# Attention, routed experts and a gated feed-forward block on one core: a split mask load, unused first products, later routing tables, and another order at the last stage's entry and group borders

## The chip, the cores and the metric

The kernel runs on one core of a Trainium2 chip. The metric is the device time of a whole execution in microseconds (us). Engines are called TensorE (PE, with its weight loads PEld), VectorE (DVE), ScalarE (ACT), GpSimd (POOL) and SyncE (SP, which here only issues DMAs).

## What is computed

Three parts in a row, all float32: attention with a plain or a dilated window of 32 keys, a layer of 8 experts of which each token takes its best two, and a gated feed-forward layer.

```
q, k, v: (4, 8, 576, 64)
scores = q @ k.T / 8, masked (heads 0-3: window 32; heads 4-7: window 32 at every 4th position), softmax, @ v
x (2304, 512); noisy = x @ w_gate + log1p(exp(x @ w_noise)) * noise; top 2 of 8, softmax of the two
out[token] += weight * (relu(x @ w1[e]) @ w2[e])        # w1 512x1024, w2 1024x512
g = x @ w_gate; (g * sigmoid(g) * (x @ w_val)) @ w_out  # 512x1536, 1536x512
```

## The kernel before

**Attention** runs in 24 steps of 96 queries and 8 heads (lines 465 to 540 on TensorE, `step`). A step `t` of TensorE makes the scores of tile `t` (L474), turns the probabilities of tile `t-1` (L486), turns x of tile `t-2` (L500), multiplies the probabilities of `t-1` with v (L511) and makes the router's logits of `t-2` (L533). VectorE scales and masks the scores (L752), takes the maximum of each row (L759) and normalizes (L769 to L775); ScalarE takes the exponentials (L1008) and copies the turned tiles (L1016, L1022). Steps 0 to 3 and the last ones are written out, steps 4 to 15 are a loop. x goes to memory by three DMAs of SP in step `t` for tile `t-3` (L409, L417), and VectorE reuses the buffer behind a wait for them (`x_out`).

**The start.** SP issues, in this order: k and q of tile 0, all masks (`cm`, 96 x 3072 bf16, L374), k and q of tile 1, the constants `cfs` (they hold the identity that the turns multiply with), v of tile 0, the router's weights `wgate`, v of tile 1, and four tables of the routing (`cbf`, noise, `crs`, `chs`). VectorE waits for the whole mask (`mask_in`) ahead of its first scores; TensorE waits for `cfs` and `wgate` together (`const_in`, 32) in step 1, behind the scores and ahead of the turns. GpSimd splits the experts' weights into a high and a low part for three products in place of one (L1161, L1163), from the first moment on.

**Routing and experts.** Behind the attention VectorE works out each token's place, GpSimd gathers tiles of 128 tokens, and TensorE runs 43 tiles through two layers (L566 to L568, L597 to L601).

**The last stage** has 6 groups of 384 tokens. A group is 12 blocks of 128 hidden columns, numbered (m, s) with m from 0 to 5 and s 0 or 1. `gate_val(n, m, s)` makes both input products of a block (24 instructions, L696 to L698); ScalarE (L1107), VectorE (L952, L954), ScalarE (L1111) and VectorE (L959) make the hidden block of them, split in a high part (`hb[:, s, 0]`) and a rest (`hb[:, s, 1]`); `project(n, m, s)` multiplies it on (9 instructions, L714 to L716). The order on TensorE is hand-written:

```
gate_val(n, 0, 0); gate_val(n, 0, 1)
for m in range(5):
    for s in range(2):
        project(n, m, s); gate_val(n, m + 1, s)
turn_x2(n + 1, 0..2)          # L679
project(n, 5, 0); project(n, 5, 1)
```

`turn_x2` turns the next group's x into PSUM (bank 3, and banks 0 and 1, which `gate_val` uses also); ScalarE rounds it into `xin[:, 0]` (`lead_x2`, L1101), VectorE stores what is left into `xin[:, 1]` (`rest_x2`, L946). The first `gate_val` of a group waits for all three rests (`f_xlo`), since its products go high x, rest of x, high x again for each of the four column blocks. At the entry into the stage ScalarE first copies the last expert tile (L1069) and issues its store (L1071).

## Time and profile before

| what | us |
| --- | --- |
| median of 3 runs (1144.14 to 1144.84) | 1144.77 |
| the profiled execution | 1144.84 |
| its span, first to last instruction | 1143.0 |
| TensorE busy | 1117.4 (98%) |
| VectorE, ScalarE, GpSimd busy | 406.9, 289.9, 477.6 |
| attention, routing, experts, last stage begin at about | 4, 118, 142, 672 |

Busy shares tell which engine is full. Where TensorE stands still, or runs slowly while it is busy, is read from its own rows: start times of like instructions, idle time in brackets with what ended it, and the granted clock of a stretch.

### The profile page before, as it was taken

The page shows a single profiled execution, that of the slowest core. Times are in us where ns is not written, and L with a number is a line of the kernel's source. Part 1 is how long each engine was busy: PE and PEld are TensorE (multiplying, and loading weights), DVE is VectorE, ACT ScalarE, POOL GpSimd, SP SyncE. Part 2 cuts the span into 40 slices and gives each one's busy share as a digit, 9 for nine tenths or more (in the row PEclk, how much of TensorE's full clock was granted, in tenths as well). Part 3 has the DMA queues.
Part 4 walks back from the last instruction along what each step waited for, and adds up shares of the span by engine and source line. Part 5 has one row for each costly group of instructions (what it writes and reads, how often), then busy time and mean ns, then how long its engine had stood idle before and what let it go on. Part 6 is the DMA issues. An engine that isn't in the chain of part 4 may idle for free.

```text
span 1143.0 us, 19487 instructions
## 1 busy us (share of the span) xinstructions
PE 1117.4 (98%) x6412; PEld 974.1 (85%) x6413; DVE 406.9 (36%) x717; ACT 289.9 (25%) x659; POOL 477.6 (42%) x331
## 2 busy tenths in 40 slices
PE   7999799999999999999999989999999999999998
PEld 6998588888888888888888879999999999999997
DVE  5888632222222222222222234332423323323322
ACT  5888212112112112112111123221221211211212
POOL 5875123688939393948967248220010200200000
PEclk9999899999999999999999999999999999999999
DMA  8988258777424242423434214020020200200000
GB/s 274 305 292 266 73 176 294 246 242 230 155 73 138 83 133 96 136 94 119 138 110 138 92 56 129 1 84 1 7 76 0 81 2 0 83 0 0 28 1 28
DMA packets 62882, 127.97 MB, mean 112 GB/s; under 512 B 11104, under 2 KB 22880, under 8 KB 62848
## 3 DMA queue, kind: packets, MB, share of 16 engines
q0 software_dynamic: 18128, 64.42, 18.4%
q1 hardware_dynamic: 32768, 41.34, 10.8%
q10 hardware_dynamic: 11952, 21.76, 5.4%
q8 instruction: 21, 0.34, 0.1%
q14 instruction: 13, 0.11, 0.0%
HBM read 94.17 MB, written 33.33 MB: 112 GB/s over the span
## 4 chain that ended last, share of the span: by engine, by line
PE 94%; DVE 3%; ACT 1%; DMA 1%; issue 1%; SPq 0%; ACTq 0%; DVEq 0%
PE bank L566 15%; PE bank L568 14%; PE bank L567 14%; PE bank L696 4%; PE bank L697 4%; PE bank L698 4%; PE wide L698 4%; PE wide L697 4%; PE wide L696 4%; PE wide L714 3%; PE wide L511 3%; PE wide L716 3%; PE wide L715 3%; PE wide L636 2%; PE bank L474 2%; PE wide L486 1%
## 5 line engine op out<-in xcount | busy, mean ns | idle before, releaser
L1161 POOL TENSOR_TENSOR wts<-stage,cfs 128x1024 fp32r<-128x1024 f32 x82 | 156.1, 1903 | 118.6 <-PE bank L568 106.8
L1163 POOL TENSOR_TENSOR wts<-stage,wts 128x1024 fp32r<-128x1024 f32 x82 | 197.3, 2406 | 6.4
L911 DVE TENSOR_TENSOR hid<-wide,hid 128x512 fp32r<-128x512 f32 x86 | 59.5, 692 | 263.2 <-ACT hid L1062 263.2
L566 PE MATMUL bank<-wts,hid 128*128 x344 | 139.5, 406 | 0.5 <-issue 0.5
L1242 POOL DMA_INDIRECT rest<-ysort,posi x36 | 34.9, 971 | 247.4 <-PE bank L679 237.7
L566 PE MATMUL bank<-wts,xin 128*128 x336 | 137.0, 408 | 0.0
L568 PE MATMUL bank<-wts,hid 128*128 x344 | 136.4, 396 | 0.0
L567 PE MATMUL bank<-wts,hid 128*128 x344 | 135.4, 393 | 0.0
L1062 ACT CAST hid<-wide 128x512 fp32r<-128x512 f32 x86 | 50.4, 586 | 331.4 <-PE wide L636 307.6
L568 PE MATMUL bank<-wts,xin 128*128 x336 | 132.6, 395 | 0.0
L567 PE MATMUL bank<-wts,xin 128*128 x336 | 131.8, 392 | 0.0
L696 PE MATMUL bank<-xin,wts 128*128 128x384 f32 x288 | 98.3, 341 | 2.7 <-DVE xin L946 2.7
L919 DVE TENSOR_SCALAR rest<-bank 128x512 f32<-128x512 f32 x86 | 59.4, 691 | 116.1 <-PE bank L568 112.1
L697 PE MATMUL bank<-xin,wts 128*128 128x384 f32 x288 | 98.3, 341 | 0.0
L698 PE MATMUL bank<-xin,wts 128*128 128x384 f32 x288 | 98.1, 341 | 0.0
L698 PE MATMUL wide<-xin,wts 128*128 128x384 f32 x288 | 97.3, 338 | 0.0
L697 PE MATMUL wide<-xin,wts 128*128 128x384 f32 x288 | 97.3, 338 | 0.0
L696 PE MATMUL wide<-xin,wts 128*128 128x384 f32 x288 | 97.2, 338 | 0.0
L568 PEld LDWEIGHTS bank<-wts,hid 128*128 128x128 f32 x344 | 64.6, 188 | 15.8
L568 PEld LDWEIGHTS bank<-wts,xin 128*128 128x128 f32 x336 | 63.1, 188 | 16.0
L567 PEld LDWEIGHTS bank<-wts,hid 128*128 128x128 f32 x344 | 64.8, 188 | 13.9
L566 PEld LDWEIGHTS bank<-wts,hid 128*128 128x128 f32 x344 | 64.6, 188 | 13.9 <-issue 0.7
(142 smaller groups left out, 1873.5 us busy)
## 6 DMA issues: line engine op xcount, KB each, us to landing
stage<-wexp POOLq DMA_DIRECT2D x64, 512.0 KB, 3.9
ysort<-rest ACTq DMA_DIRECT2D x43, 256.0 KB, 2.0
xsort<-rest SPq DMA_DIRECT2D x40, 256.0 KB, 3.3
rest<-xsort ACTq DMA_DIRECT2D x40, 256.0 KB
stage<-wffn POOLq DMA_DIRECT2D x18, 512.0 KB, 3.9
arena<-vt SPq DMA_DIRECT2D x24, 260.0 KB, 4.2
arena<-kt SPq DMA_DIRECT2D x24, 256.0 KB, 3.2
arena<-qt SPq DMA_DIRECT2D x24, 192.0 KB, 4.7
```

Source lines behind the costliest of these rows:

```text
L566: pe.matmul(dst, lhs[:, 0, c, :], w_hi_at, start=first, stop=False)
L567: pe.matmul(dst, lhs[:, 0, c, :], w_lo_at, start=False, stop=False)
L568: return pe.matmul(dst, lhs[:, 1, c, :], w_hi_at, start=False, stop=last)
L696: pe.matmul(dst[:, 0:GN], hi, xin[:, 0, c, :], start=(c == 0), stop=False)
L697: pe.matmul(dst[:, 0:GN], hi, xin[:, 1, c, :], start=False, stop=False)
L698: mm = pe.matmul(dst[:, 0:GN], lo, xin[:, 0, c, :], start=False, stop=(c == DC - 1))
L911: nc.vector.tensor_tensor(hT[:, 1, cs, :], wide[0][:, half, :].rearrange("p (c i) -> p c i", c=4), hT[:, 0, cs, :].bitcast(F32), ALU.subtr ...
L919: nc.vector.tensor_scalar(h_sb[:, 512 * j:512 * (j + 1)], bank[j][:], 0.0, None, ALU.max).then_inc(m_relu, 1)
L1062: nc.scalar.copy(hT[:, 0, 4 * half:4 * half + 4, :], wide[0][:, half, :].rearrange("p (c i) -> p c i", c=4)).then_inc(m_hhi, 1)
L1161: nc.gpsimd.tensor_tensor(hi, stage[u][:], cvec(K_ONE, 1).to_broadcast([P, CH]), ALU.mult).then_inc(w_hi, 1)
L1163: nc.gpsimd.tensor_tensor(lo, stage[u][:], hi.bitcast(F32), ALU.subtract).then_inc(w_lo, 1)
L1242: nc.gpsimd.indirect_dma_start(out=dst[i % GT], out_offset=None, in_=ysort, in_offset=bass.IndirectOffsetOnAxis(ap=posi[:, k, i:i + 1], ax ...
```

## The change

- The mask is loaded in two pieces: tile 0's part (96 x 512) where the whole stood, the other five parts behind v of tile 0. VectorE waits for the second in step 1 (`masks_in`).
- `wgate` is loaded in step 0 behind k and q of tile 2, with a semaphore of its own that TensorE waits for in step 2. In step 1 it waits for `cfs` alone.
- The four routing tables are loaded in steps 16 to 19, behind k and q and ahead of the stores of x.
- TensorE runs products of 256 columns on a tile of ones whose result nobody reads: 12 ahead of step 0's scores, 8 ahead of step 1's and 3 behind them. VectorE's first instruction writes that tile.
- GpSimd loads its first weights behind step 1's scores, not behind q and k of tile 0.
- Group 0's x is turned into banks that `gate_val` doesn't use; its first `gate_val` makes all products with the rounded x first, and waits for the rest behind them.
- SP stores the last expert tile, not ScalarE.
- In each group `gate_val(5, 1)` goes ahead of `project(4, 1)`, and the turns of the next x go behind `project(4, 1)`. ScalarE waits for that projection (`f_h_read`) before it overwrites `hb[:, 1, 0]`.

The diff, without the semaphores' names and the room for the tile of ones:

```diff
@@ -234,10 +235,17 @@
         ps_x2 = [bank[3], bank[0], bank[1]]
+        ps_x2_first = [bank[3][:], wide[1][:, 0, :], wide[1][:, 1, :]]
+        def x2_bank(n, k):
+            return ps_x2_first[k] if isinstance(n, int) and n == 0 else ps_x2[k][:]
...
@@ -369,19 +378,31 @@
+            first_mask = slice(0, PAIRS * P)
+            other_masks = slice(PAIRS * P, TPB * PAIRS * P)
             load_k(0, 0)
             load_q(0, 0)
-            sp.dma_start(masks, cm).then_inc(mask_in, 16)
+            sp.dma_start(masks[:, first_mask], cm[:, first_mask]).then_inc(mask_in, 16)
             load_k(1, 1)
...
             load_v(0, 0)
-            sp.dma_start(wgate[:], wgn).then_inc(const_in, 16)
+            sp.dma_start(masks[:, other_masks], cm[:, other_masks]).then_inc(masks_in, 16)
             load_v(1, 1)
-            sp.dma_start(cbf[:], cb).then_inc(r_const, 16)
-            sp.dma_start(noise_sb, noise).then_inc(r_const, 16)
-            sp.dma_start(crs, cr).then_inc(r_const, 16)
-            sp.dma_start(chs, ch).then_inc(r_const, 16)
+            unrolled = first + loops * TPB
+            def load_routing_table(t):
+                if t == unrolled:
+                    sp.dma_start(cbf[:], cb).then_inc(r_const, 16)
+                elif t == unrolled + 1:
+                    sp.dma_start(noise_sb, noise).then_inc(r_const, 16)
+                elif t == unrolled + 2:
+                    sp.dma_start(crs, cr).then_inc(r_const, 16)
+                elif t == unrolled + 3:
+                    sp.dma_start(chs, ch).then_inc(r_const, 16)
             rows = xrows.rearrange("(i p) c -> p i c", p=P)
@@ -403,6 +424,10 @@
                     load_q(t + 2, u)
+                if isinstance(t, int) and t == 0:
+                    sp.dma_start(wgate[:], wgn).then_inc(gate_in, 16)
+                if isinstance(t, int):
+                    load_routing_table(t)
                 if exists(t - 3):
@@ -441,6 +466,9 @@
+            sp.wait_ge(m_ycopied, MT)
+            sp.dma_start(ysort[bass.ds((MT - 1) * P, P), :], y_sb).then_inc(y_out, 16)
             with sp.Fori(0, GROUPS) as n:
@@ -455,6 +483,11 @@
+            def keep_warm_first(n):
+                for _ in range(n):
+                    pe.matmul(wide[1][:, 0, 0:CB], dummy[:, 0:P], dummy, start=True, stop=True)
             def to_rows(lo, hi):
@@ -464,6 +497,11 @@
                 t = 2 * j + u
+                if isinstance(t, int) and t == 0:
+                    pe.wait_ge(dummy_made, 1)
+                    keep_warm_first(12)
+                if isinstance(t, int) and t == 1:
+                    keep_warm_first(8)
                 if exists(t):
@@ -476,7 +514,10 @@
                 if isinstance(t, int) and t == 1:
-                    pe.wait_ge(const_in, 32)
+                    keep_warm_first(3)
+                    pe.wait_ge(const_in, 16)
+                if isinstance(t, int) and t == 2:
+                    pe.wait_ge(gate_in, 16)
                 def turn_probs(s):
@@ -676,7 +717,7 @@
                 for c in range(DC):
-                    mm = pe.transpose(ps_x2[k][:, c * P:(c + 1) * P].bitcast(F32R), ya_r[k][:, c * P:(c + 1) * P], ident_r[:])
+                    mm = pe.transpose(x2_bank(n, k)[:, c * P:(c + 1) * P].bitcast(F32R), ya_r[k][:, c * P:(c + 1) * P], ident_r[:])
                 mm.then_inc(f_xturned, 1)
@@ -698,6 +739,22 @@
+            def gate_val_first():
+                pe.wait_ge(w_lo, before + 2)
+                pe.wait_ge(f_xhi, GT)
+                for w, dst in enumerate((ps_g[0], ps_v[0])):
+                    for c in range(DC):
+                        a = 2 * CH * w + c * P
+                        pe.matmul(dst[:, 0:GN], wts[:, a:a + P], xin[:, 0, c, :], start=(c == 0), stop=False)
+                        pe.matmul(dst[:, 0:GN], wts[:, a + CH:a + CH + P], xin[:, 0, c, :], start=False, stop=False)
+                pe.wait_ge(f_xlo, GT)
+                for w, dst in enumerate((ps_g[0], ps_v[0])):
+                    for c in range(DC):
+                        a = 2 * CH * w + c * P
+                        mm = pe.matmul(dst[:, 0:GN], wts[:, a:a + P], xin[:, 1, c, :], start=False, stop=(c == DC - 1))
+                mm.then_inc(f_gv, 1)
             def project(n, m, s):
@@ -716,15 +773,23 @@
                         mm.then_inc(f_y, 1)
+                if m == FB // 2 - 2 and s == 1:
+                    mm.then_inc(f_h_read, 1)
...
-                gate_val(n, 0, 0)
+                if isinstance(n, int) and n == 0:
+                    gate_val_first()
+                else:
+                    gate_val(n, 0, 0)
                 gate_val(n, 0, 1)
                 for m in range(FB // 2 - 1):
-                    for s in range(2):
-                        project(n, m, s)
-                        gate_val(n, m + 1, s)
+                    project(n, m, 0)
+                    gate_val(n, m + 1, 0)
+                    if m < FB // 2 - 2:
+                        project(n, m, 1)
+                    gate_val(n, m + 1, 1)
+                project(n, FB // 2 - 2, 1)
                 if not last:
@@ -743,6 +808,8 @@
                 if exists(t):
+                    if isinstance(t, int) and t == 1:
+                        dve.wait_ge(masks_in, 16)
                     for s in range(2):
@@ -777,6 +844,7 @@
+            nc.vector.memset(dummy, 1.0).then_inc(dummy_made, 1)
             nc.vector.memset(cum[:, 1, 0:1], 0.0)
@@ -796,7 +864,7 @@
-            dve.wait_ge(const_in, 32)
+            dve.wait_ge(const_in, 16)
             nc.vector.tensor_copy(ident_r[:], ident).then_inc(eye_copied, 1)
@@ -943,7 +1011,7 @@
                 ks = slice(k * P, (k + 1) * P)
-                nc.vector.tensor_tensor(xin[:, 1, :, ks], ps_x2[k][:, 0:512].rearrange("p (c i) -> p c i", c=DC),
+                nc.vector.tensor_tensor(xin[:, 1, :, ks], x2_bank(n, k)[:, 0:512].rearrange("p (c i) -> p c i", c=DC),
                                         xin[:, 0, :, ks].bitcast(F32), ALU.subtract).then_inc(f_xlo, 1)
@@ -1067,8 +1135,9 @@
                 nc.scalar.copy(y_sb, bank[2][:]).then_inc(m_ycopied, 1)
-                act.wait_ge(m_ycopied, t + 1)
-                act.dma_start(ysort[bass.ds(t * P, P), :], y_sb).then_inc(y_out, 16)
+                if not (isinstance(t, int) and t == MT - 1):
+                    act.wait_ge(m_ycopied, t + 1)
+                    act.dma_start(ysort[bass.ds(t * P, P), :], y_sb).then_inc(y_out, 16)
@@ -1099,7 +1168,7 @@
                 nc.scalar.copy(xin[:, 0, :, k * P:(k + 1) * P],
-                               ps_x2[k][:, 0:512].rearrange("p (c i) -> p c i", c=DC)).then_inc(f_xhi, 1)
+                               x2_bank(n, k)[:, 0:512].rearrange("p (c i) -> p c i", c=DC)).then_inc(f_xhi, 1)
@@ -1128,6 +1197,7 @@
                     lead_x2(n + 1, 1)
+                act.wait_ge(f_h_read, n + 1)
                 lead_h2(n, m, 1)
@@ -1179,10 +1249,10 @@
-            pool.wait_ge(qk_in[0], 32)
+            pool.wait_ge(scores, 4)
             for c in range(2):
                 pool.dma_start(stage[c][:], raw(0, c)).then_inc(w_in[c], 16)
-            pool.wait_ge(const_in, 32)
+            pool.wait_ge(const_in, 16)
             expert_weights(0, 0)
```

**TensorE at the start.** `wide` takes the unused products, `arena` holds q, k, v and the probabilities, `bank` the scores. Before:

```order
L474 MATMUL bank<-arena 96x128 [waits qk_in0]
L474 MATMUL bank<-arena 96x128 x7
L474 MATMUL bank<-arena 96x128 [waits masked,qk_in1]
L474 MATMUL bank<-arena 96x128 x7
L486 MATMUL wide<-cfs,arena 128x96 [waits expd,const_in]
L486 MATMUL wide<-cfs,arena 128x96 x3
```

and now:

```order
L489 MATMUL wide<-arena 128x256 [waits dummy_made]
L489 MATMUL wide<-arena 128x256 x11
L512 MATMUL bank<-arena 96x128 [waits qk_in0]
L512 MATMUL bank<-arena 96x128 x7
L489 MATMUL wide<-arena 128x256 x8
L512 MATMUL bank<-arena 96x128 [waits masked,qk_in1]
L512 MATMUL bank<-arena 96x128 x7
L489 MATMUL wide<-arena 128x256 x3
L527 MATMUL wide<-cfs,arena 128x96 [waits expd,const_in]
```

Three runs of unused products stand around the scores of steps 0 and 1, the second one ahead of the wait for VectorE.

**SP at the start.** `cm` are the masks. Before:

```order
L367 DMA arena<-qt 128x384
L374 DMA arena<-cm 96x3072
L364 DMA arena<-kt 128x512
L367 DMA arena<-qt 128x384
L377 DMA cfs<-cf 128x288
L370 DMA arena<-vt 128x520
L379 DMA wgate<-wgn 128x64
L370 DMA arena<-vt 128x520
L381 DMA cbf<-cb 128x256
```

and now:

```order
L376 DMA arena<-qt 128x384
L385 DMA arena<-cm 96x512
L373 DMA arena<-kt 128x512
L376 DMA arena<-qt 128x384
L388 DMA cfs<-cf 128x288
L379 DMA arena<-vt 128x520
L390 DMA arena<-cm 96x2560
L379 DMA arena<-vt 128x520
L373 DMA arena<-kt 128x512
L376 DMA arena<-qt 128x384
L428 DMA wgate<-wgn 128x64
```

The larger piece of the mask has moved behind v of tile 0, `wgate` behind k and q of tile 2, and the tables are gone from here.

**TensorE at the first border between groups.** Rows of `xin,wts` are `gate_val(0, 5, 1)`, rows of `ident_r` the turns, rows of `wts,hid` projections. Before, the last product of `gate_val(0, 5, 1)`, the turns, and the first product of `project(0, 5, 0)`:

```order
L698 MATMUL wide<-xin,wts 128x384
L679 MATMUL bank<-ident_r,rest_r 128x128 [waits x2_made]
L679 MATMUL bank<-ident_r,rest_r 128x128 x3
L679 MATMUL bank<-ident_r,rest_r 128x128 [waits f_h,x2_made]
L679 MATMUL bank<-ident_r,rest_r 128x128 x3
L679 MATMUL bank<-ident_r,rest_r 128x128 [waits f_h,x2_made]
L679 MATMUL bank<-ident_r,rest_r 128x128 x3
L714 MATMUL wide<-wts,hid 128x512 [waits f_hlo,w_lo]
```

and now, from the last product of `gate_val(0, 5, 1)` on:

```order
L739 MATMUL wide<-xin,wts 128x384
L771 MATMUL wide<-wts,hid 128x512 [waits f_hlo]
L772 MATMUL wide<-wts,hid 128x512
L773 MATMUL wide<-wts,hid 128x512
L771 MATMUL wide<-wts,hid 128x512
L772 MATMUL wide<-wts,hid 128x512
L773 MATMUL wide<-wts,hid 128x512
L771 MATMUL bank<-wts,hid 128x512
L772 MATMUL bank<-wts,hid 128x512
L773 MATMUL bank<-wts,hid 128x512
L720 MATMUL bank<-ident_r,rest_r 128x128 [waits x2_made]
L720 MATMUL bank<-ident_r,rest_r 128x128 x3
```

`project(0, 4, 1)` has moved from ahead of `gate_val(0, 5, 1)` to behind it, so that its nine products stand between the gate and the turns. ScalarE's and VectorE's orders are as before; ScalarE only waits for `f_h_read` too, behind its two roundings of x and ahead of the hidden block's.

## Rows read from the trace of the kernel before

**Rows 1.** The page, part 4: the chain of waits by engine
```profile
PE 94%; DVE 3%; ACT 1%; DMA 1%; issue 1%; SPq 0%; ACTq 0%; DVEq 0%
```

**Rows 2.** Chain of waits, in order of time, first piece (start, us, what)
```profile
1.67 6.09 DMA arena<-cm
```

**Rows 3.** Timeline, 0 to 30 us: start, us, engine, line, tiles [idle before]
```profile
3.97 2.02 PE L474 MATMUL bank<-arena 64*96 64x128 f32 x16 [3.97 <-DMA arena<-qt]
...
7.78 0.69 DVE L752 SCALAR_TENSOR_TENSOR arena<-bank,arena 96x512 f32<-96x512 f32 x1 [5.94 <-DMA arena<-cm]
...
9.22 2.59 ACT L1008 ACTIVATE arena<-arena,nmax 96x128 f32<-96x128 f32 x8 [7.17 <-DVE nmax L759]
...
9.93 2.03 PE L474 MATMUL bank<-arena 64*96 64x128 f32 x16 [3.94 <-DVE arena L752]
11.90 1.25 PEld L486 LDWEIGHTS wide<-cfs,arena 96*128 96x128 f32 x8 [0.29 <-DMA wgate<-wgn]
...
13.47 2.79 PE L511 MATMUL wide<-arena 128*96 128x65 f32 x16
...
16.19 1.90 PE L474 MATMUL bank<-arena 64*96 64x128 f32 x16
...
21.35 1.12 PE L474 MATMUL bank<-arena 64*96 64x128 f32 x16
```

**Rows 4.** Windows: busy by engine, granted clock, DMA share, GB/s, at the start
```profile
4.00:5.00 1.00, 1.00 (x10) 1.00 (x12) 0.00 (x0) 0.00 (x0) 0.77 (x2) 1.00 0.74 250
```

**Rows 5.** DMA issues, 87 to 91 us: median us to landing
```profile
xrows<-arena SPq DMA_DIRECT2D x3, 51.0 KB, 4.0
```

**Rows 6.** Timeline, 86 to 110 us: store of x, reuse of its buffer
```profile
90.33 0.92 SPq L417 DMA_DIRECT2D xrows<-arena  x2
...
96.43 0.69 DVE L775 TENSOR_TENSOR arena<-wide,rinv 96x512 f32<-96x512 f32 x1
...
101.95 0.69 DVE L775 TENSOR_TENSOR arena<-wide,rinv 96x512 f32<-96x512 f32 x1 [1.18 <-DMA xrows<-arena]
```

**Rows 7.** Timeline, 661 to 692 us: entry into the last stage
```profile
671.56 1.14 PE L679 MATMUL bank<-ident_r,rest_r 128*128 128x128 f32 x12
...
672.76 1.56 ACT L1101 CAST xin<-bank 128x512 fp32r<-128x512 f32 x3 [0.41 <-PE bank L679]
...
675.41 0.42 PE L696 MATMUL bank<-xin,wts 128*128 128x384 f32 x1 [2.71 <-DVE xin L946]
```

**Rows 8.** Windows, 676 to 681 us: granted clock at the entry
```profile
676.00:681.00 5.00, 5.00 (x22) 5.00 (x21) 0.00 (x0) 0.00 (x0) 4.60 (x4) 0.66 0.34 108
```

**Rows 9.** Timeline, 117 to 150 us: an idle stretch and products behind it
```profile
126.84 0.66 PE L547 MATMUL bank<-ohs,cbf 128*128 128x144 bf16 x4 [1.54 <-DVE ohs L825]
...
127.30 2.83 PE L456 MATMUL bank<-cbf 128*128 128x256 bf16 x24
```

**Rows 10.** Windows, 118 to 146 us: granted clock behind that stretch
```profile
127.00:130.00 3.00, 3.00 (x28) 2.60 (x26) 2.25 (x7) 0.13 (x1) 0.00 (x0) 1.00 0.00 0
```

**Rows 11.** Timeline, 748 to 765 us: the first border between groups
```profile
748.38 1.14 PE L679 MATMUL bank<-ident_r,rest_r 128*128 128x128 f32 x12
...
748.97 1.07 ACT L1101 CAST xin<-bank 128x512 fp32r<-128x512 f32 x2
...
749.36 0.47 PE L714 MATMUL wide<-wts,hid 128*128 128x512 f32 x1
...
750.17 1.28 DVE L946 TENSOR_TENSOR xin<-bank,xin 128x512 fp32r<-128x512 f32 x2
...
751.30 0.39 PE L716 MATMUL bank<-wts,hid 128*128 128x512 f32 x1
751.37 0.55 DVE L959 TENSOR_TENSOR hid<-rest,hid 128x384 fp32r<-128x384 f32 x1
...
751.97 0.50 PE L714 MATMUL wide<-wts,hid 128*128 128x512 f32 x1 [0.28 <-DVE hid L959]
```

**Rows 12.** Waits, 680 to 1143 us: us in total, times, longest
```profile
PE wide L714 <- DVE hid L959: 2.2, 6, 0.8
```

More of the change, by code:

```diff
@@ L127, in build @@
         rinv = sb("rinv", [QT, 2, PAIRS])
-        ARENA = 9860 + TPB * PAIRS * P // 2
+        ARENA = 9988 + TPB * PAIRS * P // 2
         early = ExitStack()
@@ L176, in build @@
         ld = part(TT * 16).rearrange("p (i e) -> p i e", i=TT)
+        dummy = part(CB // 2).bitcast(BF16)
         turned = part(NAT * P, 48)
@@ L191, in build @@
         cand_room = part(MT * (E - 1))
-        assert at[0] <= ARENA - NAT * P - KR - HF // 2 - TT * (E + 32) - TPB * PAIRS * P // 2, at[0]
+        assert at[0] <= ARENA - CB // 2 - NAT * P - KR - HF // 2 - TT * (E + 32) - TPB * PAIRS * P // 2, at[0]
         at[0] = 0
@@ L236, in build @@
         ps_x2 = [bank[3], bank[0], bank[1]]
+        ps_x2_first = [bank[3][:], wide[1][:, 0, :], wide[1][:, 1, :]]
+        def x2_bank(n, k):
+            return ps_x2_first[k] if isinstance(n, int) and n == 0 else ps_x2[k][:]
         mask_in = sem("mask_in")
         const_in = sem("const_in")
+        gate_in = sem("gate_in")
+        masks_in = sem("masks_in")
+        dummy_made = sem("dummy_made")
         r_const = sem("r_const")
@@ L313, in build @@
         f_ycopied = sem("f_ycopied")
+        f_h_read = sem("f_h_read")
         o_out = [sem(f"o_out{k}") for k in range(GT)]
```

## The prediction

> **What bounds the kernel now.** I began with the chain of waits by engine: TensorE holds 94% of it [rows 1], so time is won only where TensorE stands still, waits or runs slowly. I then read its timeline at the places that the change touches; they are the start, the entry into the last stage and the six group ends. Between them its rows follow each other without idle time worth a row, so a microsecond won at one place arrives at the end.
>
> *The start.* TensorE makes step 0's scores at 3.97. VectorE can't mask them until the mask has landed, at 1.67 + 6.09 = 7.76 [rows 2], and starts at 7.78 [rows 3]. Its two passes let TensorE start step 1's scores at 9.93, 2.15 later. The turns start at 11.90, when `wgate` lands, which they don't need. Scores take 2.03 in step 1 and 1.12 in step 3, for the same sixteen records [rows 3]: the first run at 1.2 GHz, the latter at 2.4 GHz. The clock column shows 1.00 in 4 to 5 us all the same [rows 4]; I go by the durations. The Trainium skill ("TensorE: Matmul & The Clock Gate", Part 1, "Seeing it yourself") calls the trace's clock events unreliable at times. If the column were right there, unused products would win nothing, and the start would give 1.1, its lower bound below, in place of 4.7.
>
> *The entry.* The turns end, ScalarE rounds x three times in 1.56 from 672.76, 0.41 late because it first issues a store, and TensorE waits 2.71 for VectorE's rests, until 675.41 [rows 7]. From 676 to 681 the granted clock averages 0.66 [rows 8]: 5 x 0.34 = 1.7 us of full clock are lost behind that idle time.
>
> *The group ends.* `project(n, 5, 1)` waits for its own hidden block: TensorE idles 2.2 in six waits, of which the last group's is 0.8 and the other five 0.28 each [rows 12].
>
> **The start, step by step.** The first mask is a sixth of the bytes. Its landing isn't in the trace. It can't beat q of tile 0, issued just ahead of it, which lands by 3.97; at worst it lands as late as the whole did, at 7.76. I take about 4.8, nearer to q's, since it is smaller than q. Then VectorE waits for scores instead, at half clock until about 3.97 + 1.9 = 5.9. Step 1's scores start 2.15 later, at 8.05 instead of 9.93. The 12 unused products cover the time before 3.97: 24 of the same width take 2.83 at full clock [rows 9], so about 0.12 each, 0.24 at half, 2.9 in all from about 1.0 on. They delay the scores by nothing. The 8 of step 1 take at most 1.9 and end at 7.9, still under the wait for VectorE. With this work TensorE has been busy nearly without a gap from 1.0 to 8; I take it to be at 2.4 GHz from step 1's scores on.
>
> The scores then take 1.12, to 9.2, and three unused products end at 9.5. ScalarE's exponentials start 1.44 after VectorE (9.22 less 7.78) and last 2.59 [rows 3], so 7.35 to 9.95. The second half of the turns starts there and ends near 10.4; the first copy allows the product with v at about 10.6 (before: 13.47). That one took 2.79; scaled by 1.12/2.03 it is 1.54. Step 2's scores so start at 12.1, or 12.3 if the second piece of the mask lands 6.1 after its issue near 4.0 and the masking takes 2.15 from there. Before, it was 16.19. The step from there to 21.35 took 5.16 with its scores still at 1.90 [rows 3]; at full clock it loses 0.8 for these. Sum: 16.19 - 12.3 = 3.9, and 0.8 more: **-4.7**. Bounds: with every product still at half clock, the chain is 8.05 + 2.03, 0.7 for the three unused products, 1.57 from turns to the v product and 2.72 from it to step 2's scores, 15.1 in all, and nothing in the step after: -1.1. With full clock already in step 0's scores and no wait for the second mask: -5.5. `wgate` and GpSimd's later weights cost nothing: the first is needed near 13, five us or more after its issue, and GpSimd has slack in the attention's steps. If k and q of tile 2 (issued near 6) came late, this would be the next wait.
>
> **Tables in steps 16 to 19.** Each is one issue ahead of the stores of x in SP's queue. SP's two last stores go out from 90.33 to 91.25 and VectorE overwrites an x buffer at 96.43 [rows 6]; landings take 4.0 [rows 5], so 1.2 us are spare, and an issue takes about half of one. Usually nothing is lost. But at 101.95 VectorE did wait 1.18 for such a store [rows 6]. Bounds 0 and 4 x 1.2 = 4.8; I take **+0.5**, the cost of one short wait out of four, nearer to the usual row.
>
> **The entry.** `lead_x2` starts 0.41 earlier as ScalarE issues no store; SP has nothing else to do then. The first sixteen gate products need only the rounded x, complete 1.56 after 672.35, at 673.9. With 0.15 of handover (at 751.97 it was 0.05 behind VectorE's end [rows 11]) they start at 674.1 rather than 675.41: **-1.3**. Two rests took 1.28 at the border [rows 11], so three take 1.9 behind the first rounding and end at 674.9, under those sixteen. Idle time then is 1.4 instead of 2.71. Does the clock still fall? In the routing an idle stretch of 1.54 was followed by full clock [rows 9, 10]; I take the fall to be gone: **-1.7**, bounds 0 and -1.7. What speaks against it: a microsecond of turns stands ahead of the idle time here.
>
> **The group ends.** After 751.30 the next product could have started about 0.24 later (nine started from 749.36 to 751.30 [rows 11]), at 751.54; it started at 751.97, and its own start-up adds 0.1: 0.53 per border, five of them. In the last group the idle time is 0.5 more: 1.05. Together 3.7. Now count from T, the end of `gate_val(n, 5, 1)` (748.38 at the first border). The projection that moved takes 2.1, the turns 1.0, `project(n, 5, 0)` 2.2: `project(n, 5, 1)` is due at T + 5.3, where it was due at T + 3.2. The hidden block comes later too: ScalarE's two roundings start 0.59 after the turns (748.97) and take 1.07, to T + 3.8; its cast follows, where f_h_read (T + 2.1) is long given. VectorE starts two rests at about T + 3.3, is free at T + 4.6, and ends the rest of the hidden block (0.55) near T + 5.15. Ready 0.15 ahead: **-3.7** in all, bounds -3.7 and -1.0, if only the last group, which has no turns, gains. The price is a thin margin.
>
> Sum on the profiled execution: 1144.84 - 4.7 + 0.5 - 1.3 - 1.7 - 3.7 = 1133.9. That execution stands 0.07 above the median of 1144.77, which I neglect.
>
> **The rivals.** (A) This forecast, 1133.9. (B) The clock falls again at the entry, since turns and idle time together are still 2.4: +1.7, 1135.6. For it: the fall before, behind 1.0 of turns and 2.71 of idle time; against it: rows 9 and 10. (C) The unused products don't bring the clock up before step 1's turns: up to +3.6, 1137.5, and 1139.2 with B. For it: in the old trace work from 9.93 on ran at half clock until nearly 18. (D) The borders' margin of 0.15 is too thin, and rounding x ahead of the hidden block is what ends last: +2.7, 1136.6. (E) Slower: the tables' transfers push the stores of x back, step after step. From 16 to 23 that is eight steps; once a store lands 2.6 later than the 4.0 of now, each waits 1.4, which is 11.2 and eats the whole gain. If the landings became 6.1, as the whole mask's [rows 2], and q's and k's followed, with 2 us a step, it would be 16 - 0.5 more: 1149. Against it: the tables are small beside what a step moves, and there are four of them.
> That the change doesn't do what it says is C's case: products that don't raise the clock.
>
> **Chances.** A 0.45, B 0.27, C 0.15, D 0.09, E 0.03, anything else 0.01. The likeliest gives the time. The range reaches down by the start's bound (0.8), the tables' 0.5 and a vanished wait of 0.5 at step 21, to 1132, and up to 1139.3, which takes in B, D and C with B. About 0.2% (2.3 us) is what a measurement of this kernel can tell from no change: faster 0.96, same 0.02, slower 0.02.
>
> **What would show it.** Masking starts near 5.9 and ends its wait on TensorE's scores; step 1's scores near 8.05 with 1.12, step 3's near 16.6; no wait of VectorE for x stores in steps 17 to 20; the first gate product 0.4 + 0.9 earlier against the turns, the clock at 1.00 in the 8 us behind it; no idle row at `project(n, 5, 1)` in six groups. I am wrong if step 1's scores still take 2.0, if a later step than 2 waits for k or q, or if the wait at a border only changes its name.

## The result and the profile after

| what | before, same session | after |
| --- | --- | --- |
| median, us | 1145.73 (20 runs) | 1137.62 (20 runs) |
| lowest and highest | 1143.51, 1154.14 | 1133.98, 1144.43 |
| ratio, 95% interval | | 0.9924 [0.9909, 0.9939] |
| profiled execution, span | 1144.84, 1143.0 | 1134.0, 1132.2 |

The change makes the kernel faster by 0.76% (the ratio is of the means). The forecast was 1133.9 with a range of 1132.0 to 1139.3: the profiled execution lies 0.1 above it, the median 3.7. Both facts need an explanation, and they have different ones. One part of the 3.7 is in the base: the forecast takes its 10.9 off one execution of 1144.84, and the median of its twenty runs in the table is 1145.73, 0.9 higher. Between the two medians the gain is 8.1.

**Where the profiled execution gained.** Five landmarks that both traces have cut the difference of the two spans, 10.8, into pieces: step 3's and step 23's scores, the first turn of the last stage's entry, and the first gate products of its first two blocks.

| stretch | before | after | difference | forecast |
| --- | --- | --- | --- | --- |
| start of the span to step 3's scores | 21.35 | 17.39 | -3.96 | -4.7 |
| to step 23's scores (the tables) | 88.47 | 87.92 | -0.55 | +0.5 |
| to the entry's first turn (routing, experts) | 561.74 | 562.11 | +0.37 | 0 |
| to the first gate product | 3.85 | 2.40 | -1.45 | -1.3 |
| to the second block's first gate product (the clock) | 5.81 | 4.25 | -1.56 | -1.7 |
| to the end of the span (the borders) | 461.78 | 458.13 | -3.65 | -3.7 |

The page of after gives the chain by engine (part 4), which answers to [rows 1]:

```profile
PE 96%; DVE 1%; ACT 1%; DMA 1%; issue 1%; SPq 0%; ACTq 0%; DVEq 0%
```

TensorE's share rose from 94 to 96%, VectorE's fell from 3 to 1%: waits went, and no other engine took their place.

**The start.** Timeline of after, 0 to 20 us (start, duration, engine, line, operation, tiles; in brackets the idle time ahead and what ended it), against [rows 2, 3]:

```profile
1.21 2.74 PE L489 MATMUL wide<-arena 128*128 128x256 bf16 x12 [1.21 <-DVE arena L847]
...
4.06 2.02 PE L512 MATMUL bank<-arena 64*96 64x128 f32 x16
...
6.20 0.69 DVE L819 SCALAR_TENSOR_TENSOR arena<-bank,arena 96x512 f32<-96x512 f32 x1 [4.07 <-PE bank L512]
...
8.35 1.12 PE L512 MATMUL bank<-arena 64*96 64x128 f32 x16 [0.78 <-DVE arena L819]
...
10.68 0.69 DVE L819 SCALAR_TENSOR_TENSOR arena<-bank,arena 96x512 f32<-96x512 f32 x1 [1.77 <-DMA arena<-cm]
10.89 1.54 PE L552 MATMUL wide<-arena 128*96 128x65 f32 x16
...
12.83 1.12 PE L512 MATMUL bank<-arena 64*96 64x128 f32 x16 [0.40 <-DVE arena L819]
...
17.39 1.12 PE L512 MATMUL bank<-arena 64*96 64x128 f32 x16
```

The twelve unused products (L489) end ahead of step 0's scores. VectorE's first masking waits for TensorE's scores now, not for a DMA, and starts 1.58 earlier than before. Step 1's scores take 1.12, so the clock is up by 8.35. But masking step 1 waits 1.77 for a DMA again, for the second piece of the mask. The chain of waits shows how long that piece took, issued at 4.03 and landed at 10.66:

```profile
4.03 6.63 DMA arena<-cm
```

The forecast had 6.1. Step 2's scores come at 12.83 rather than the 12.3 of the plan.

**The entry.** Timeline of after, 655 to 690 us, against [rows 7]:

```profile
667.42 0.47 PE L720 MATMUL bank<-ident_r,rest_r 128*128 128x128 f32 x4
...
668.11 0.59 ACT L1170 CAST xin<-bank 128x512 fp32r<-128x512 f32 x1
...
668.58 1.10 ACT L1170 CAST xin<-wide 128x512 fp32r<-128x512 f32 x2
...
669.82 0.41 PE L749 MATMUL bank<-xin,wts 128*128 128x384 f32 x1 [1.25 <-ACT xin L1170]
...
672.68 1.55 PE L755 MATMUL bank<-xin,wts 128*128 128x384 f32 x8
```

The first gate product waits 1.25, for ScalarE, in place of 2.71 for VectorE, and the rest's eight products (L755) follow without a wait. The window behind that idle time (us, busy time of PE, PEld, DVE, ACT and POOL, then the granted clock) answers to [rows 8]:

```profile
674.00:680.00 6.00, 6.00 (x34) 5.68 (x33) 3.37 (x5) 1.50 (x3) 5.60 (x4) 1.00 0.38 111
```

The clock reads 1.00 there and in every window from 670 to 690, where it was 0.66 from 676 to 681. The time won shows in the second block's first gate product, before and after:

```profile
681.22 0.34 PE L696 MATMUL wide<-xin,wts 128*128 128x384 f32 x1
...
674.07 0.34 PE L737 MATMUL wide<-xin,wts 128*128 128x384 f32 x1
```

It starts 5.81 behind the first block's before, 4.25 after.

**The group ends.** The waits of after between 674 and 1132 us list no row of PE at all; the six of 2.2 [rows 12] are gone. How near it was is in the timeline of the first border, against [rows 11]:

```profile
741.30 1.15 PE L720 MATMUL bank<-ident_r,rest_r 128*128 128x128 f32 x12
...
743.63 0.55 DVE L1027 TENSOR_TENSOR hid<-rest,hid 128x384 fp32r<-128x384 f32 x1
...
744.46 0.39 PE L771 MATMUL wide<-wts,hid 128*128 128x512 f32 x1
```

VectorE ends the rest of the hidden block at 743.63 + 0.55 = 744.18, and TensorE reaches `project(n, 5, 1)` at 744.46: ready 0.28 ahead, where the forecast had 0.15.

**Where the median lost.** The runs of after scatter over 10.5 us; the twenty of before scatter as widely, over 10.6. Each run of after comes with its mean granted clock. At 0.997 stand seven of the twenty, with times from 1133.98 to 1136.7 and a median of 1135.0; seven stand at 0.992 to 0.995, from 1136.3 to 1138.3; six stand at 0.988 to 0.991, from 1138.9 to 1144.4. The question for the experiments was whether this scatter is lost clock, where it is lost, and which part of the change brought it.

### The profile page after: what moved, and what is told of

It is laid out like the page before. It is cut to its first block, busy times and chain, and to the rows that moved or that the text cites. A ratio compares the mean times of both kernels' runs of the same rounds, so it can differ in the third digit from the quotient of the medians.

```text
span 1132.2 us, 19542 instructions
## 1 busy us (share of the span) xinstructions
PE 1115.3 (99%) x6435; PEld 971.8 (86%) x6436; DVE 406.6 (36%) x718; ACT 290.2 (26%) x659; POOL 476.4 (42%) x331
## 4 chain that ended last, share of the span: by engine, by line
PE 96%; DVE 1%; ACT 1%; DMA 1%; issue 1%; SPq 0%; ACTq 0%; DVEq 0%
PE bank L607 15%; PE bank L609 14%; PE bank L608 14%; PE wide L737 4%; PE wide L738 4%; PE wide L739 4%; PE bank L737 4%; PE bank L738 4%; PE bank L739 4%; PE wide L771 3%; PE wide L552 3%; PE wide L773 3%; PE wide L772 3%; PE wide L677 2%; PE bank L512 2%; PE wide L527 2%
## 5 line engine op out<-in xcount | busy, mean ns | idle before, releaser
L739 PE MATMUL bank<-xin,wts 128*128 128x384 f32 x280 | 94.6, 338 | 0.0
L738 PE MATMUL bank<-xin,wts 128*128 128x384 f32 x280 | 94.6, 338 | 0.0
L737 PE MATMUL bank<-xin,wts 128*128 128x384 f32 x280 | 94.6, 338 | 0.0
```

What stands on the lines that cost most here:

```text
L737: pe.matmul(dst[:, 0:GN], hi, xin[:, 0, c, :], start=(c == 0), stop=False)
L738: pe.matmul(dst[:, 0:GN], hi, xin[:, 1, c, :], start=False, stop=False)
L739: mm = pe.matmul(dst[:, 0:GN], lo, xin[:, 0, c, :], start=False, stop=(c == DC - 1))
```

## The experiments

**The same kernel again, and three parts apart.** My theory was that the low clock of some runs falls at the start, and that the parts add up. `again` is the changed kernel as it is.

> The changed kernel once more, unaltered, for the spread of its runs. Theory 1: the gains at the four places are in every run, and runs above 1134 us differ by stretches at half clock; so over the runs, time rises with lost clock (1 less the mean clock, times the span) about one to one, and the fastest are at a mean clock of 0.997. Theory 2: the start itself differs from run to run (masks or unused products that fail); then runs of one mean clock differ by 3 us or more.

It took 1135.05 (1133.74 to 1142.74, 5 runs), 0.9898 [0.9866, 0.993] of before. This time the profile caught a run at 0.990, of 1142.74. Its timeline, 0 to 36 us:

```profile
7.90 1.12 PE L512 MATMUL bank<-arena 64*96 64x128 f32 x16 [1.28 <-DVE arena L819]
...
11.45 0.69 DVE L819 SCALAR_TENSOR_TENSOR arena<-bank,arena 96x512 f32<-96x512 f32 x1 [2.98 <-DMA arena<-cm]
...
13.59 1.12 PE L512 MATMUL bank<-arena 64*96 64x128 f32 x16 [1.60 <-DVE arena L819]
...
20.29 2.03 PE L512 MATMUL bank<-arena 64*96 64x128 f32 x16
...
28.06 2.02 PE L512 MATMUL bank<-arena 64*96 64x128 f32 x16
...
34.30 1.12 PE L512 MATMUL bank<-arena 64*96 64x128 f32 x16
```

and its windows:

```profile
12.00:13.00 1.00, 0.00 (x0) 0.00 (x0) 0.96 (x3) 0.12 (x1) 0.00 (x0) 1.00 1.05 388
...
16.00:32.00 16.00, 16.00 (x110) 15.37 (x109) 8.18 (x16) 7.71 (x24) 14.62 (x10) 0.50 0.64 193
```

Steps 1 and 2 make their scores at full clock (1.12), steps 3 and 4 at half (2.03, 2.02), step 5 at full again. Ahead of step 2 TensorE had nothing to do: the window 12 to 13 holds not one product, while VectorE masks what the second piece held up until 11.45. From 16 to 32 the granted clock is 0.50, with TensorE busy for all 16 us. Step 5's scores start at 34.30, in the first profile at 26.22: 8.1 later, and the two executions differ by 8.7. Half the clock for 16 us is 8 of the 1141 us, 0.7%, and 0.997 less 0.007 is the 0.990 that this run shows. So this run is one fall at the start. That the idle time of 1.60 brought the fall is told by the order of events: the scores right behind it still took 1.12. That the other low runs are the same is argued from their clocks; they have no trace.

`no_unused` drops the 23 products and what announces their tile:

```diff
                 if isinstance(t, int) and t == 0:
-                    pe.wait_ge(dummy_made, 1)
-                    keep_warm_first(12)
-                if isinstance(t, int) and t == 1:
-                    keep_warm_first(8)
...
-                    keep_warm_first(3)
                     pe.wait_ge(const_in, 16)
```

> The changed kernel without the 23 products whose result nobody reads. Theory 1 (they raise the clock): step 1's scores again take 2.0 us in place of 1.12, step 3's start near 19.5 to 20.3 us in place of 17.39, and the time is 2 to 3 us above that of the changed kernel at the same mean clock. Theory 2 (the early mask alone gives the start's gain): step 3's scores start at 17.4 to 17.9 all the same.

Its timeline, 0 to 22 us:

```profile
8.31 2.02 PE L507 MATMUL bank<-arena 64*96 64x128 f32 x16 [2.26 <-DVE arena L813]
...
14.54 2.01 PE L507 MATMUL bank<-arena 64*96 64x128 f32 x16
...
19.81 1.12 PE L507 MATMUL bank<-arena 64*96 64x128 f32 x16
```

Step 3 comes 2.4 later than in after, since steps 1 and 2 run at half clock: the products do what they are for. The median is 1136.65 (1135.06 to 1137.46, 6 runs), 0.9903 [0.9876, 0.9931], 1.6 above the 1135.05 of `again`, and no run is long. All six stand at 0.997, but that number doesn't see the start: the clock column reads 1.00 from 4 to 18 us here, over scores of 2.02.

`border_only` is the kernel before with the new order of the group ends and `f_h_read`, nothing else; `entry_only` is the kernel before with `gate_val_first`, the other banks and SP's store:

```diff
+                    if m < FB // 2 - 2:
+                        project(n, m, 1)
+                    gate_val(n, m + 1, 1)
+                project(n, FB // 2 - 2, 1)
```

```diff
-                gate_val(n, 0, 0)
+                if isinstance(n, int) and n == 0:
+                    gate_val_first()
+                else:
+                    gate_val(n, 0, 0)
```

> The kernel before with the new order at the group borders alone. Theory: no idle time ahead of the last projection in any of the six groups (0.28 us in five and 0.8 in the last before), and from the first border's gate to the end 3.7 us less; the time 3.7 us below before. Rival (the wait moves to the rounding of x): less than 2 us, with idle time of TensorE ahead of the next group's first product.

> The kernel before with the changed entry into the last stage alone (banks, products with rounded x first, the last expert tile stored by SyncE). Theory: the first gate product starts 2.4 us after the turns' start in place of 3.85, and the clock stays at 1.00 behind it, so 1.4 + 1.7 = 3.1 us less. Rival (whether the clock falls depends on more than the length of the idle time): 1.4 us only in this trace, with a mean clock near 0.66 for some 5 us behind the entry, and runs of both kinds.

`border_only` took 1141.14 (10 runs), 0.9951 [0.9933, 0.9969]; from the second block's first gate product to the end it takes 458.12, 3.66 less than before and within 0.01 of after. `entry_only` took 1142.64 (10 runs), 0.9962 [0.9942, 0.9981]; turns to gate 2.40, gate to gate 4.25, the numbers of after, together -3.0. The entry's line, in `entry_only`:

```profile
673.21 0.42 PE L715 MATMUL bank<-xin,wts 128*128 128x384 f32 x1 [1.26 <-ACT xin L1128]
```

Both parts are whole by themselves. None of their twenty runs has a clock of 0.991 or less, but their times scatter by 5.8 and 5.9 us, and all ten of `entry_only` stand at 0.997. So the kernel before has a scatter that its mean clock doesn't show. One source is its start: `border_only`'s profile, of its slowest run, has step 4's scores at 30.12, where before has them at 25.72. Mean clocks are therefore compared below only among kernels whose unused products have raised the clock at the start.

**The start taken apart.** `unused_only` is the kernel before with the 23 products and their tile, and the whole mask as it was. `mask_three` is the changed kernel with the mask in three pieces, so that tile 1's no longer travels with four others:

```diff
             load_q(1, 1)
+            sp.dma_start(masks[:, second_mask], cm[:, second_mask]).then_inc(masks_in, 16)
             sp.dma_start(cfs[:], cf).then_inc(const_in, 16)
             load_v(0, 0)
-            sp.dma_start(masks[:, other_masks], cm[:, other_masks]).then_inc(masks_in, 16)
+            sp.dma_start(masks[:, other_masks], cm[:, other_masks]).then_inc(late_masks_in, 16)
...
+                    if isinstance(t, int) and t == 2:
+                        dve.wait_ge(late_masks_in, 16)
```

> The kernel before with the 23 unused products alone. Theory (they raise the clock, the whole mask's wait then leaves 2 us or more of idle time): step 1's scores take 1.12 us, step 3's start near 19.2 us (21.35 before) in runs where the clock holds, and near 22 to 28 us where it falls behind the idle time; so a wider spread than before and no clear gain, 1142 to 1150 us. Rival (the products' gain is independent of the mask): 2 us less in all runs.

> The changed kernel with tile 1's mask as a third piece of its own, loaded right behind q of tile 1, and the other four tiles' where the second piece stood (awaited in step 2). Theory (VectorE's wait for the second piece leaves TensorE idle for up to 1.6 us ahead of step 2's scores, and behind that the clock can fall and stay low for some 17 us of the attention, since its own products don't raise it): that idle time is at most 0.2 us, step 3's scores start near 16.9 us, and no run is at a mean clock of 0.990; median 1134.0 or lower, where the changed kernel has 1135 to 1137.6. Rival (the clock's fall has nothing to do with this wait): runs of 1141 us and more at 0.990 stay, about one in four. Second rival: k and q of tile 2 are what ends last in its place, with idle time of 1 us or more ahead of step 2's scores.

`unused_only`: 1144.75 (10 runs), 0.9997 [0.9982, 1.0012]. The products raise the clock here too: the second eight take 1.09. Behind them TensorE waits 2.33 for VectorE, whose mask is late as before, and then step 1's scores run slowly all the same:

```profile
6.05 1.09 PE L463 MATMUL wide<-arena 128*128 128x256 bf16 x8
...
9.47 1.95 PE L486 MATMUL bank<-arena 64*96 64x128 f32 x16 [2.33 <-DVE arena L765]
...
19.32 1.12 PE L486 MATMUL bank<-arena 64*96 64x128 f32 x16
```

This is a second fall behind a wait at the start, and a short one: the granted clock is 0.50 from 10 to 13 us and 1.00 from 13 to 14. Step 3's scores still come 2.0 sooner than the 21.35 of before, and the median is 1.6 below the 1146.31 of before, measured beside it. The means are equal, though, since two of the ten runs are long (1148.01 at a clock of 0.990, 1151.06 at 0.988). So without the early mask the products win in some executions and show no gain over all of them. `mask_three`: 1134.24 (1133.74 to 1134.57, 4 runs), 0.9896 [0.9878, 0.9913], clocks 0.995 to 0.997. VectorE waits for the mask no more. Step 2's scores come 0.4 sooner than in after, and what ends last there is q of tile 2:

```profile
12.43 1.12 PE L515 MATMUL bank<-arena 64*96 64x128 f32 x16 [1.03 <-DMA arena<-qt]
```

The rival "the next wait takes its place" holds in part: TensorE idles 1.03 there, longer than the 0.40 in after's profile. But the four runs lie within 0.83 us, at a median 0.3 above the forecast for the other kernel.

`entry_fill` is after with ten unused products in the entry's 1.25 of idle time. It tells whether the clock is ever lost there.

> The changed kernel with ten unused products of 256 columns (1.2 us) between the turns and the first gate product. Theory (1.3 us of idle time there is short enough for the clock already): no change, within 0.5 us at the same mean clock, the first gate product at 2.4 to 2.5 us behind the turns' start. Rival (some runs lose 1.7 us behind this idle time): the runs' mean clock is higher by 0.001 to 0.0015 in these, and their median 1 us lower.

1137.29 (1133.99 to 1143.39, 8 runs), 0.9927 [0.9902, 0.9951]: no gain, and two of eight runs at 0.988 and 0.990. Filling that idle time shows no help, and in the profiles of after and `entry_only` the clock stayed up behind it. At the start VectorE waited for the second mask piece until 11.50, TensorE idled 1.41, and the clock held all the same:

```profile
13.64 1.12 PE L512 MATMUL bank<-arena 64*96 64x128 f32 x16 [1.41 <-DVE arena L820]
```

The profile held something else, of the kind of the tables' rival (E), once. Timeline, 84 to 97 us:

```profile
87.21 1.43 SPq L402 DMA_DIRECT2D arena<-cr  x1
...
90.45 1.49 PE L512 MATMUL bank<-arena 64*96 64x128 f32 x16 [1.03 <-DMA arena<-qt]
...
91.27 0.69 DVE L843 TENSOR_TENSOR arena<-wide,rinv 96x512 f32<-96x512 f32 x1 [2.05 <-DMA xrows<-arena]
```

A table's issue takes 1.43 on SP's queue where others take 0.43, VectorE waits 2.05 for a store of x, TensorE idles 1.03 for q ahead of step 19, and behind that the clock falls: it averages 0.57 from 91 to 95, which is 1.7 us of full clock. Steps 18 to 20 take 11.2 in place of 8.74: +2.5 in this execution, whose mean clock is 0.994. That the table's issue set off the rest is argued from the order of these rows.

`tables_early` is after with the four tables back at the start, behind v of tile 1:

```diff
             load_v(1, 1)
+            sp.dma_start(cbf[:], cb).then_inc(r_const, 16)
+            sp.dma_start(noise_sb, noise).then_inc(r_const, 16)
+            sp.dma_start(crs, cr).then_inc(r_const, 16)
+            sp.dma_start(chs, ch).then_inc(r_const, 16)
```

> The changed kernel with the four routing tables loaded at the start again, behind v of tile 1. Theory (they stand ahead of k and q of tile 2 in SyncE's queue, 3.6 us of issues): k of tile 2 is issued near 8.6 us in place of 6.15, and step 2's scores wait for it, starting 1 to 2 us later than 12.83 with idle time of TensorE, so that the clock falls in some runs. Rival (the queue has room): step 2's scores at 12.8 as before, and the only difference is at steps 16 to 19, under 0.5 us.

1135.68 (1135.27 to 1137.13, 4 runs), 0.9912 [0.9893, 0.9931]. SP issues k of tile 2 at 7.38 rather than 6.15, and step 2's scores wait for q:

```profile
13.80 1.12 PE L501 MATMUL bank<-arena 64*96 64x128 f32 x16 [1.59 <-DMA arena<-qt]
```

Step 3's scores come at 18.24, 0.85 later than in after. Not all of that is the tables' doing: the second mask piece also landed later here (VectorE's masking starts at 11.12, in after at 10.68), and in `again` and `entry_fill`, whose tables are late, step 2's scores come at 13.59 and 13.64. Steps 16 to 23 take 30.16, in after 30.21: the tables' new place costs nothing in the usual execution.

**Is it the idle time?** `gap_filled` leaves the loads as they are in after and fills the idle time behind step 1 with products into a bank that nothing reads then. `tables_late` puts the tables behind step 22's stores of x.

```diff
+                if isinstance(t, int) and t == 2:
+                    for _ in range(14):
+                        pe.matmul(bank[3][:, 0:CB], dummy[:, 0:P], dummy, start=True, stop=True)
```

> The changed kernel with 14 more unused products (1.65 us) ahead of step 2's scores; all loads and waits stay as they are, so the second piece of the mask is as late as before. Theory (what lets the clock fall in the attention is TensorE's idle time in this wait, not the late load itself): TensorE idles under 0.5 us there, no run is at a mean clock of 0.990 or 0.991 with half clock between 15 and 33 us, and step 3's scores start at 17.5 to 18.5 us. Rival (the clock falls by what attention products do, whatever the idle time): one run in four still at 0.990 and 1141 us or more.

> The changed kernel with the four tables loaded in step 22, behind its stores of x, when no more k, q or v are loaded. Theory (the tables in steps 16 to 19 stretch SyncE's queue and at times leave a store of x or a q too late): no wait for x over 0.5 us and none for q from step 16 to 20, step 23's scores 0.2 to 0.5 us earlier against step 16's than in the changed kernel (105.31 - 75.10 = 30.2 us there, 34.9 in the slow profile of the last call). Rival (these waits are the weight loads' doing): waits of 0.5 to 1.5 us at steps 18 to 21 stay.

`gap_filled`: 1135.43 (1134.71 to 1136.07, 4 runs), 0.9903 [0.9885, 0.9921], clocks 0.994 to 0.997. VectorE waited 2.65 for the mask, so step 2 came late; without the products TensorE would have idled about 1.3 (an estimate from the same rows: the product with v ends at 12.28, VectorE's second masking at 13.42, and the scores follow it by 0.15):

```profile
12.12 1.69 PE L507 MATMUL bank<-arena 128*128 128x256 bf16 x14
13.74 1.12 PE L515 MATMUL bank<-arena 64*96 64x128 f32 x16
```

The scores follow the unused products at once, step 3's start at 18.13, and the clock holds. `tables_late`: 1135.19 (1133.85 to 1143.59, 8 runs), 0.9932 [0.9904, 0.9961], and three of eight at 0.988 to 0.990, as with after. Its steps 16 to 23 take 30.41 against 30.21, so the gain of 0.2 to 0.5 that I expected isn't there. Its start is the forecast's: the second mask piece landed by 10.07, 6.04 after its issue, and step 2's scores follow the product with v without idle time:

```profile
12.34 1.12 PE L513 MATMUL bank<-arena 64*96 64x128 f32 x16
```

(The 34.9 in that expectation is a misreading: the execution of `again` took 114.35 - 83.18 = 31.2 there.)

`combined` puts together the three pieces, v of tile 1 behind q of tile 2, the tables behind step 22, and 58 instead of 24 of the old unused products ahead of the routing's slots (`keep_warm`), where after's granted clock is 0.50 from 132 to 136.

> The changed kernel with all that the runs so far point to: tile 1's mask as a piece of its own, v of tile 1 behind k and q of tile 2, the tables in step 22, and 58 unused products in place of 24 ahead of the last table products of the routing, so that TensorE doesn't idle 4.3 us there. Theory: step 3's scores near 16.3 us, no half clock behind 130 us, median 1133.0 or less, at least 1 us under the changed kernel's and without runs of 1137 us or more. Rival (the routing's stretch at half clock hides under VectorE and the gathers): the time from the last attention step to the first expert product stays at 33.7 us, and the median is that of the kernel with three mask pieces, 1134.2.

1134.6 (1133.35 to 1135.69, 4 runs), 0.9894 [0.9876, 0.9912]. The routing's part shrank from 33.66 to 33.26 (step 23's scores to the first expert product). But the clock fell in the attention, from 44 to 48 us, behind 0.63 of idle time for q, and the sum is no better than `mask_three`'s:

```profile
44.01 1.92 PE L516 MATMUL bank<-arena 64*96 64x128 f32 x16 [0.63 <-DMA arena<-qt]
```

The mean clock of this run is 0.997 nonetheless, since the routing's stretch lost less than in after. `mask_three_again` repeats the best:

> The kernel with three mask pieces once more, unaltered, for more runs of it. With the second mask piece in one, runs at a mean clock of 0.991 or less were 13 of 45; with the gap ahead of step 2's scores closed, in one way or the other, 0 of 12. Theory (the idle time in the wait for the second piece is what lets the clock fall): none or at most one of these runs at 0.991 or less, median 1134 to 1135. Rival (chance): two or three of some eight runs at 0.991 or less, 1138 us and more.

1134.06 (1133.97 to 1134.49, 4 runs), 0.988 [0.9838, 0.9922], clocks 0.993 to 0.997.

All kernels with unused products and the early mask, by whether TensorE's wait in step 2 for the mask's second piece stays open:

| that wait | kernels | runs | with a clock of 0.991 or less |
| --- | --- | --- | --- |
| open | after, `again`, `entry_fill`, `tables_late`, `tables_early` | 45 | 13 (6 of 20, 2 of 5, 2 of 8, 3 of 8, 0 of 4) |
| mask sooner, or filled | `mask_three` twice, `gap_filled`, `combined` | 16 | 0 |
| open, no unused products | `no_unused` | 6 | 0 |

If the 16 had the odds of the 45, none at all would come up with 0.71 to the 16th power, 0.4%; as 13 of 45 is itself uncertain, an exact test of the two groups gives 3%. Single kernels prove less: 7% for the eight runs of `mask_three`, 26% for the four of `gap_filled`, 13% for the six of `no_unused`. `unused_only`, where the whole mask is late, has 2 of 10. The kernel before has 2 of the 58 runs measured beside the experiments (1155.51 at 0.988, 1153.98 at 0.987), so a low run can also come without the change.

The table is ordered by which load is late, not by how long TensorE idled. That length alone doesn't decide: ahead of step 2's scores it was 1.60 in `again`, where the clock fell, but 1.59 in `tables_early` and 1.41 in `entry_fill`, where it held, and 1.03 and 0.74 in the profiles of `mask_three`, which has no low run.

## Why the forecast was right, and where it was wrong

**The 0.1 on the profiled execution is luck in part.** Its misses cancel: the start gained 0.7 less and the routing took 0.4 more, the tables' stretch came out 1.05 better than forecast, and the other three are within 0.15 each. It was also one of the fastest of twenty runs. The mechanisms are checked one by one.

**The group ends: right**, -3.65 for -3.7, alone and together with the rest, and the margin stood at 0.28.

**The entry: right**, -1.45 for -1.3, and the clock stayed up behind 1.25 of idle time: -1.56 for -1.7. Rival B fell. `entry_fill` shows no more to win there.

**The first mask and the products: right as a mechanism.** VectorE waited for scores, step 1's took 1.12, step 3's came at 17.39. `unused_only` adds what the sum didn't say: behind a late mask the clock that the products raised falls again, and the mean of ten runs shows no gain.

**The start's size: one term off.** The step was "or 12.3 if the second piece of the mask lands 6.1 after its issue". It landed 6.63 after it, in `again` 7.39, in `entry_fill` 7.45, and in `tables_late` 6.04, where step 2's scores came at 12.34, as forecast. In after and `again` they came at 12.83 and 13.59, and after's delay is 0.5 of the 0.7 that the start fell short. A fixed time stood where one was needed that differs from execution to execution.

**The start's clock: the step that failed.** I took TensorE "to be at 2.4 GHz from step 1's scores on" and asked of the second piece's wait only how late it makes step 2. I asked of the entry's idle time whether the clock falls behind it, and gave that a rival, but not of the idle time that the change itself makes at the start. In the old kernel's profile the clock came up only near 18, so waits ahead of that cost their own length alone. In the new one, where the mask's second piece holds up step 2, about 3 runs of 10 are low, 3.9 to 9.4 us above the 1135.0 of the runs at 0.997; the one with a trace shows the clock fall behind that wait, which costs 8 us. With the wait closed, by an earlier mask or by products, none of 16 runs is low. What exactly in that wait lets the clock fall stays open, since idle time of the same length held elsewhere. The low runs are the better part of the distance between profile and median: the seven runs of after at 0.997 have a median of 1135.0, 2.6 below the median of all, and `mask_three` stands at 1134.2. Another 0.9 is the base, an execution that was faster than the old kernel's median. C names the same engine and clock but another event: the clock did rise in time in both profiles of this kernel. That C's 1137.5 lies next to the median of 1137.62 is a coincidence.

**The tables: +0.5 was mis-sized.** The stretch of steps 3 to 23 became 0.55 shorter. The waits for stores of x in it are seven of 2.4 in all, the longest 0.6, where before had two of 1.9. The 0.55 isn't the move's doing either: `tables_early`, with the tables at the start, takes 87.95 for that stretch, after 87.92, `tables_late` 88.37. What rival E describes happened once, locally, for 2.5. `tables_late` doesn't beat the new place.

**Not forecast:** routing and experts took 0.37 more. No experiment was made on it.

**Open.** `tables_early` idled 1.59 ahead of step 2's scores, and none of its four runs is low; four are too few to say that it can't be. Why the second piece lands after 6.0 in one execution and 7.4 in another is not shown. Of the changed kernel's and its variants' runs at 0.992 to 0.995 the one trace, `entry_fill`'s, shows a short fall in the attention, from 91 to 95 us; `combined` has one from 44 to 48. So the clock can also fall behind other waits, for q, and then for about 4 us; how often that happens isn't counted. `combined` bundles four edits, so its fall can't be laid to one.

## What to carry to other kernels

Whoever brings the clock up early must look at every wait that follows: idle time that cost its own length before can now cost the clock too. Place the small load that the next step needs ahead of the bulk that later steps need, then read step after step what ends last. And forecast the median of many runs, not one trace: ask which wait is long in one execution and short in another, and what a long one sets off.

## What the runs showed of the hardware

**The clock came back late under the attention's own products.** In `again` TensorE was busy 16.00 of 16 us from 16 to 32, with float32 products of 64 to 128 rows and 16 to 128 columns and turns among them, at a granted clock of 0.50 throughout. Twenty bf16 products of 256 columns with sixteen scores between them had brought scores from 2.02 at 4.06 to 1.12 at 8.35 in after. The Trainium skill ("TensorE: Matmul & The Clock Gate", "HAM oscillation — how this bites in real kernels") describes short runs of products between waits for a DMA that fall back to the lower clock each time; the waits in its example are about 3 to 5 us. Here idle time of 1.60 was followed by a fall in `again`, of 1.03 in `entry_fill` and of 0.63 in `combined`, and not by one in `tables_early`, with 1.59.

**The clock column can read 1.00 over half clock.** `border_only`'s attention ran at half clock until 30 us, by scores of 2.02 in steps 2 and 3, and its window says:

```profile
16.00:30.00 14.00, 14.00 (x106) 13.24 (x105) 7.76 (x16) 6.56 (x21) 12.81 (x10) 1.00 0.64 206
```

The clock is 1.00 there, but 106 products in 14 us are 7.6 a us, near the 6.9 of `again` at 0.50 and far from the 12.4 of after from 20 to 25 us (62 in 5). That agrees with the Trainium skill ("TensorE: Matmul & The Clock Gate", "Seeing it yourself"), which says that the trace's clock events have been seen to be unreliable. The scores also show that the kernel before has a start that differs between executions: steps at half clock until nearly 18 in one, until 30 in the other.

**One small DMA's issue isn't a fixed price.** SP's issues of loads take 0.33 to 0.43 in the start of after, 0.59 once. `wgate`'s takes 0.43 there, 0.74 in `mask_three` and 0.96 in before, and a table's 1.43 in `entry_fill`, in the execution in which VectorE then waited 2.05 for a store.
